# Attention and two MLPs: heads of a pair on alternate partitions, key buffers cleared whole, MLP outputs in thirds

**Profile.** The page is one execution under the profiler, slowest core; times in us unless marked ns, Lnnn a source line. Parts: engine busy times, 40 slices in busy tenths (PEclk is TensorE's granted clock), DMA queues, the critical chain, the costliest instruction groups (busy, mean ns, idle before and its releaser), DMA issues.

```text
span 613.5 us, 11498 instructions
## 1 busy us (share of the span) xinstructions
PE 605.0 (99%) x4438; PEld 563.4 (92%) x4438; DVE 368.0 (60%) x813; ACT 222.1 (36%) x508; POOL 280.6 (46%) x229
## 2 busy tenths in 40 slices
PE   8899999999999999999999999999999999999998
PEld 6699999999999999988989989989989989989987
DVE  7688495855846787836536636536446446446452
ACT  2588463523622654521421422332332322232210
POOL 4587944550550487962451461452352353350300
PEclk9899999999999999999999999999999999999999
DMA  8863020210110220120220110120120030010012
GB/s 259 246 205 107 32 70 2 69 69 2 69 69 2 69 69 1 70 70 1 68 70 2 69 68 1 56 83 1 46 92 2 16 119 4 2 70 1 0 52 103
DMA packets 15909, 36.92 MB, mean 60 GB/s; under 512 B 2032, under 2 KB 2544, under 8 KB 15856
## 3 DMA queue, kind: packets, MB, share of 16 engines
q1 hardware_dynamic: 15696, 35.91, 17.6%
q10 hardware_dynamic: 160, 0.30, 0.2%
HBM read 33.84 MB, written 2.36 MB: 59 GB/s over the span
## 4 chain that ended last, share of the span: by engine, by line
PE 96%; DMA 3%; SPq 1%; issue 0%; DVE 0%
PE ps L1359 31%; PE ps L1361 31%; PE ps L1360 31%; DMA k_buf<-in_k 3%; PE ps L1347 1%; PE ps L1302 1%; PE ps L1315 1%; SPq L394 0%; SPq L390 0%; PE ps L1294 0%; SPq L412 0%; DVE y L1093 0%; SPq L389 0%; SPq L427 0%
## 5 line engine op out<-in xcount | busy, mean ns | idle before, releaser
L1359 PE MATMUL ps<-xf_hi,wa_hi 128*128 128x288 f32 x672 | 199.4, 297 | 0.0
L1360 PE MATMUL ps<-xf_lo,wa_hi 128*128 128x288 f32 x672 | 198.3, 295 | 0.0
L1361 PE MATMUL ps<-xf_hi,wa_lo 128*128 128x288 f32 x672 | 197.6, 294 | 0.0
L547 POOL TENSOR_TENSOR wb_lo<-raw_b,wb_hi 128x512 fp32r<-128x512 f32 x48 | 61.1, 1304 | 180.3 <-ACT wb_hi L699 180.3
L1359 PEld LDWEIGHTS ps<-xf_hi,wa_hi 128*128 128x128 f32 x672 | 126.0, 187 | 0.9 <-ACT wa_hi L690 0.2
L1360 PEld LDWEIGHTS ps<-xf_lo,wa_hi 128*128 128x128 f32 x672 | 126.1, 188 | 0.5
L1361 PEld LDWEIGHTS ps<-xf_hi,wa_lo 128*128 128x128 f32 x672 | 126.5, 188 | 0.0
L1361 PE MATMUL ps<-wb_hi,h_lo 128*128 128x512 f32 (+1 forms) x292 | 113.0, 387 | 0.0
L1360 PE MATMUL ps<-wb_lo,h_hi 128*128 128x512 f32 (+1 forms) x292 | 113.0, 387 | 0.0
L1359 PE MATMUL ps<-wb_hi,h_hi 128*128 128x512 f32 (+1 forms) x292 | 112.8, 386 | 0.0
L1093 DVE SCALAR_TENSOR_TENSOR y<-ps,p_norm,y 128x512 f32<-128x512 f32 (+1 forms) x64 | 47.5, 742 | 102.3 <-PE ps L1361 102.3
(11 more groups left out here) (91 smaller groups left out, 782.6 us busy)
## 6 DMA issues: line engine op xcount, KB each, us to landing
raw_a<-in_wa SPq DMA_DIRECT2D x48, 256.0 KB, 3.5
raw_b<-in_wb SPq DMA_DIRECT2D x24, 512.0 KB, 4.1
q_buf<-in_q SPq DMA_DIRECT2D x8, 288.0 KB, 4.4
v_loc<-in_v_near SPq DMA_DIRECT2D x4, 512.0 KB, 4.8
result<-y SPq DMA_DIRECT2D x8, 256.0 KB, 2.0
k_buf<-in_k SPq DMA_DIRECT2D x14, 144.0 KB, 5.1
v_str<-in_v_far SPq DMA_DIRECT2D x4, 384.0 KB, 5.3
k_buf<-in_k ACTq DMA_DIRECT2D x2, 144.0 KB, 4.7
```

The source lines that it names most:

```text
L547: nc.gpsimd.tensor_tensor(wb_lo[:, :, cols], raw_b[:, :, cols], wb_hi[:, :, cols].bitcast(F32), ALU.subtract).then_inc(s_wb_lo, 1)
L1359: nc.tensor.matmul(dst, a_hi, b_hi, start=first, stop=False)
L1360: nc.tensor.matmul(dst, a_hi, b_lo, start=False, stop=False)
L1361: return nc.tensor.matmul(dst, a_lo, b_hi, start=False, stop=last)
```

**Timings so far.**

| | us |
|---|---|
| time, median of 3 (614.31 to 615.5) | 614.49 |
| time of the profiled execution | 615.25 |
| its span on the core | 613.5 |
| TensorE busy | 605.0 (99%) |
| VectorE / ScalarE / GpSimd busy | 368.0 / 222.1 / 280.6 |
| longest loads in the chain that ended last, all of keys: from 4.01, from 11.21, from 19.41 | 5.29, 7.25, 5.36 |
| DMA share and rate, 5 to 10 us | 1.02, 272 GB/s |
| DMA share and rate, 10 to 15 us | 1.01, 324 GB/s |

**Reference program.**

```python
# attention: batch 2, 8 heads, seq 576, head_dim 64; heads 0-3 local, 4-7 strided
scores = q @ k.T / sqrt(64)
mask_local = (rel >= 0) & (rel < 32)
mask_strided = (rel >= 0) & (pos_k % 32 == pos_q % 32)
x = softmax(where(mask, scores, -1e9)) @ v          # -> (1152, 512)
# MLP 1: w_in (512, 2048), w_out (2048, 512)
h = maximum(x @ w_in, 0); x = (h * h) @ w_out
# four experts: w1 (4, 512, 1024), w2 (4, 1024, 512)
out = sum_e p[:, e:e+1] * (maximum(x @ w1[e], 0) @ w2[e])
```

**Change tried.** Queries are laid out on the host so that the two heads' dimensions alternate by partition (head h on partitions h, h+2, ...), and each key load writes every second partition of its tile. Key buffers are cleared whole, 128 x 608, five of them by VectorE ahead of its other fills and one by GpSimd, and each of the first six key loads waits for its buffer's clearing; the first pair's second head is loaded by the sync queue and no more by ScalarE's. In blocks 2 to 5 of MLP 1 the outputs are computed in token thirds of 384: an even block makes two thirds (eight tiles), of which the second waits for the next block's first half of tokens, an odd block one third (four tiles).

```diff
+    WIDE = N // 3
...
+        def wide(t):
+            return 2 <= t < BLOCKS1 - 2
+        def y_count(t):
+            return KT if wide(t) and t % 2 else 2 * KT
...
         def y_place(t, i):
+            if wide(t):
+                third, dt = divmod(i, KT)
+                third += 2 * (t % 2)
+                return dt, third, slice(third * WIDE, (third + 1) * WIDE)
             if t == 0:
                 half, dt = divmod(i, KT)
             else:
                 dt, half = divmod(i, 2)
-            return dt, half
+            return dt, half, slice(t % 2 * CT + half * HT, t % 2 * CT + (half + 1) * HT)
...
+        def rows_of(at, h):
+            return kT[h:P:2, at, h, STRIDE:STRIDE + S]
...
                 sp.dma_start(qT[:, at, :], qt[b, pair, :, :]).then_inc(s_q_in[at], 16)
-                if n > 0:
-                    for h in range(2):
-                        d = slice(h * DH, (h + 1) * DH)
-                        sp.dma_start(kT[d, at, h, STRIDE:STRIDE + S], kt[b, pair, d, :]).then_inc(s_k_in[at], 16)
+                for h in range(2):
+                    if n + h > 0:
+                        if n == 0:
+                            sp.wait_ge(s_clear, 1)
+                        elif n < QK_BUFS:
+                            sp.wait_ge(s_edge, 2 * n + h)
+                        sp.dma_start(rows_of(at, h), kt[b, pair, h, :, :]).then_inc(s_k_in[at], 16)
...
+            nc.gpsimd.memset(kT[:, 0, 1, :], 0.0).then_inc(s_clear, 1)
             across_blocks(across[0], 4)
...
-                    act.wait_ge(s_b, b_count(2 * s - 1) + 2 * d + 2)
+                    act.wait_ge(s_b, b_count(2 * s - 1) + (d + 1) * y_count(2 * s - 1) // KT)
...
-            for h in range(2):
-                d = slice(h * DH, (h + 1) * DH)
-                nc.scalar.dma_start(kT[d, 0, h, STRIDE:STRIDE + S], kt[0, 0, d, :]).then_inc(s_k_in[0], 16)
+            act.wait_ge(s_edge, 1)
+            nc.scalar.dma_start(rows_of(0, 0), kt[0, 0, 0, :, :]).then_inc(s_k_in[0], 16)
...
             nc.vector.memset(ones[:, :].bitcast(F32), 1.0).then_inc(s_warm, 1)
+            for buf in range(QK_BUFS):
+                for h in range(2):
+                    if (buf, h) != (0, 1):
+                        nc.vector.memset(kT[:, buf, h, :], 0.0).then_inc(s_edge, 1)
             nc.vector.memset(raw_prob[:, :, :, KW:KW + 1], 1e-9).then_inc(s_fill, 1)
             nc.vector.memset(prob[:, :, :, LOCAL_GROUPS * KW:], 0.0).then_inc(s_fill, 1)
             nc.vector.memset(v_end[KW:P, :, :, :, :], 0.0).then_inc(s_fill, 1)
-            for buf in range(QK_BUFS):
-                for h in range(2):
-                    d, other = slice(h * DH, (h + 1) * DH), slice((1 - h) * DH, (2 - h) * DH)
-                    nc.vector.memset(kT[other, buf, h, :], 0.0).then_inc(s_edge, 1)
-                    nc.vector.memset(kT[d, buf, h, 0:STRIDE], 0.0).then_inc(s_edge, 1)
...
-                if n < QK_BUFS:
-                    pe.wait_ge(s_edge, 4 * (n + 1))
...
-                for i in range(2 * KT):
-                    dt, half = y_place(t, i)
+                for i in range(y_count(t)):
+                    dt, part, tok = y_place(t, i)
...
+                    if wide(t) and c == 0 and i == KT:
+                        pe.wait_ge(s_h_lo, tile_count(t + 1, C21, 1))
```

More of the change, by code:

```diff
@@ L191, in attention_then_mlps @@
         s_edge = sem("s_edge")
+        s_clear = sem("s_clear")
         s_fill = sem("s_fill")
@@ L330, in out_parts @@
             return [slice(0, D)]
+        def wide(t):
+            return 2 <= t < BLOCKS1 - 2
+        def y_count(t):
+            return KT if wide(t) and t % 2 else 2 * KT
         def y_tiles(t):
-            return 2 * KT * min(t, BLOCKS1)
+            return sum(y_count(i) for i in range(min(t, BLOCKS1)))
         def b_count(t):
             if moe1(t):
-                return 2 * KT * t
-            return 2 * KT * BLOCKS1 + (t - BLOCKS1) // 2 * TILES + t % 2 * EVEN_TILES
+                return y_tiles(t)
+            return y_tiles(BLOCKS1) + (t - BLOCKS1) // 2 * TILES + t % 2 * EVEN_TILES
         def products(t, k, u):
@@ L1071, in y_tile @@
             def y_tile(t, i):
-                dt, half = y_place(t, i)
+                dt, part, tok = y_place(t, i)
                 n = b_count(t) + i
-                tok = slice(t % 2 * CT + half * HT, t % 2 * CT + (half + 1) * HT)
                 dve.wait_ge(s_b, n + 1)
-                src = ps[:, BBANK + n % 2, 0:HT]
+                src = ps[:, BBANK + n % 2, 0:tok.stop - tok.start]
                 if t < 2:
@@ L1429, in outputs_of_block @@
                         pe.wait_ge(s_h_lo, 8)
-                    if c == 0 and half == 0:
+                    if wide(t) and c == 0 and i == KT:
+                        pe.wait_ge(s_h_lo, tile_count(t + 1, C21, 1))
+                    if c == 0 and part == 0:
                         pe.wait_ge(s_wb_hi, KT * s + dt + 1)
@@ L1434, in outputs_of_block @@
                         pe.wait_ge(s_y, n - 1)
-                    tok = slice(c * CT + half * HT, c * CT + (half + 1) * HT)
                     d = slice(dt * P, (dt + 1) * P)
                     for ft in range(FT):
-                        ins = three_passes(ps[:, BBANK + n % 2, 0:HT], wb_hi[:, ft, d], wb_lo[:, ft, d],
+                        ins = three_passes(ps[:, BBANK + n % 2, 0:tok.stop - tok.start], wb_hi[:, ft, d], wb_lo[:, ft, d],
                                            h_hi[:, ft, tok], h_lo[:, ft, tok], ft == 0, ft == FT - 1)
@@ L1506, in by_pairs, with alternating @@
         b, h, s, dh = a.shape
-        a = a.reshape(b, h // 2, 2, s, dh).transpose(0, 1, 2, 4, 3).reshape(b, h // 2, 2 * dh, s)
-        far = a[:, h // 4:].reshape(b, h // 4, 2 * dh, s // 32, 32).swapaxes(3, 4)
-        return np.concatenate([a[:, :h // 4], far.reshape(b, h // 4, 2 * dh, s)], axis=1)
+        a = a.reshape(b, h // 2, 2, s, dh).swapaxes(3, 4)
+        far = a[:, h // 4:].reshape(b, h // 4, 2, dh, s // 32, 32).swapaxes(4, 5)
+        return np.concatenate([a[:, :h // 4], far.reshape(b, h // 4, 2, dh, s)], axis=1)
+    def alternating(a):
+        b, pairs, two, dh, s = a.shape
+        return a.swapaxes(2, 3).reshape(b, pairs, two * dh, s)
     def values(v):
@@ L1538 @@
     near, last, far = values(inputs["v"])
-    laid_out = {"q": by_pairs(inputs["q"]), "k": by_pairs(inputs["k"]), "v_near": near, "v_last": last, "v_far": far,
+    laid_out = {"q": alternating(by_pairs(inputs["q"])), "k": by_pairs(inputs["k"]), "v_near": near, "v_last": last, "v_far": far,
                 "wa": np.concatenate([groups_a(inputs["moe_w_in"][None]), groups_a(inputs["moe2_w1"])]),
```

**Estimate beforehand.** It took TensorE's matmuls to bound the MLPs and the loads to bound the first 25 us: 614.5 - 1.3 (fewer matmuls) - 0.6 (start) - 0.6 (clock) = 612.0 us, range 609.6 to 613.8.

**Outcome.** The kernel needs nearly the same time, 0.34% less.

| | before | after |
|---|---|---|
| time, median (range), us | 614.18 (612.22 to 615.5, 10 runs) | 611.79 (610.51 to 616.07, 10 runs) |
| ratio, 95% interval | | 0.9966 (0.9951 to 0.9981) |
| profiled execution, us | 615.25 | 616.07 |
| its span on the core, us | 613.5 | 614.3 |
| its mean granted clock | 0.997 | 0.994 |

The change takes 614.18 - 611.79 = 2.4 us off. The profiled execution of after is the slowest of its ten, and its start must be read with that in mind: TensorE ran at half clock (1.2 GHz instead of 2.4) for 6.8 us of it, while the other nine had a mean granted clock of 1.000. "After" is the changed kernel, "before" the one it was made from.

The account below looks back on a forecast made before the run.

Parts of the forecast that it names:

- Fewer matmuls: MLP blocks 2 to 5: 384 matmuls become 288, so 96 x 13.3 ns = 1.3 us go, all on the path.
- No new wait in the MLPs: Odd MLP blocks shrink from 12.8 to 8.3 us; VectorE and ScalarE have time left, no new wait expected.
- Key loads faster on alternate partitions: First 25 us: 1.44 MB of keys at 324, not 272 GB/s, 0.8 us less; net 0.6 us off the start.
- The price of clearing first: Start: key loads wait for memsets (0.56 us each), the first starts about 0.9 us later; counted within the net 0.6 us.
- The strongest way to a slower kernel: Start: later loads pushed back 1 us, alternate partitions gain nothing, slow clock a microsecond longer; 615.2 us; slower given 0.06.
- Less half clock: After TensorE's key wait ending at 24.9 us: a shorter wait lowers the loss of clock, 0.6 us off.
- the loads' term: Start: faster key loads on alternate partitions less the cost of clearing first, net 0.6 us off.

Follow-up runs that it names:

- the attention part alone: Kernel before plus only alternate partitions, whole clearings and waits of the first key loads, MLP outputs in halves as before: 613.01 us, ratio 0.998 (0.9966 to 0.9993).

**Why the prediction was right.**

The main cause, outright: the kernel became 2.4 us faster (614.18 to 611.79 us, ratio 0.9966, 0.9951 to 0.9981), of which 1.0 us is MLP matmuls that are no longer there, and about 1.4 us is a shorter start. The alternate partitions are what shortens it: with them alone put back the kernel took 613.79 us, 1.6 to 2.0 us more than the whole change, and key loads took 4.4 us to land instead of 3.8. The forecast was 612.0 us within 609.6 to 613.8; the sum held, but one of its terms was not real and others were mis-sized, and that they made up for each other is luck.

- **Fewer matmuls: right in kind, a little too large.** The step took a fixed 13.3 ns off for each of 96 matmuls, 1.3 us. Measured were 1.0 us: from one and the same matmul near the end of attention to the end, profiles show 559.2 us without the thirds and 558.2 us with them. A matmul of 384 columns took 173.3 ns as the line through 288 and 512 columns says. The 288-column ones of the output blocks were cheaper than the 133.3 ns used: four tile additions of the kernel before follow each other from 145.78 to 150.56 us, 36 matmuls, 132.8 ns. 384 x 132.8 - 288 x 173.3 ns = 51.0 - 49.9 = 1.1 us.
- **No new wait in the MLPs: right.** The odd blocks were to shrink to 8.3 us. From 60 us to the end neither profile shows a wait of TensorE, and the tail is 1.0 us shorter against 1.1 us of matmul price.
- **Key loads faster on alternate partitions: right in kind, under-sized, and derived from a rate that did not come.** The forecast gave 0.6 us net: 0.8 us for a rate that was to rise from 272 to 324 GB/s from 5 to 10 us, less a price of clearing. With the attention part alone the kernel took 613.01 us against 614.38, 1.4 us less; with the whole change but the old partitions it took 613.79 us, about 1.8 us over what it should with the new ones (1.4 us in executions at full clock). But the rate in that stretch was 237, 279 and 293 GB/s in three profiles with alternate partitions, and 266 to 309 in five with neighbouring ones. What changed in all of them is the landing: 3.7 to 3.8 us after issue in the median, not 4.4 to 5.1, at a DMA share of 0.89 to 0.91 instead of 0.94 to 0.98 from 3 to 23 us. By themselves, in one execution, three stages of 14 key loads from two queues took 9.7 us (64 neighbouring partitions, halves in turn), 9.2 us (alternate) and 11.5 us (both queues on the same half); from one queue both layouts moved 228 to 230 GB/s. So loads in flight together that write the same half cost; that this is what the kernel lost is not shown, as its halves come in turn from one queue. The Trainium skill, "SBUF — State Buffer", section on the DMA port swizzle, says that a range of 64 neighbouring partitions reaches only 8 of SBUF's 16 DMA ports; the measured 228 GB/s of the third stage, against 272 on alternate partitions, agrees in direction. With the halves in turn the two queues together moved 277 GB/s.
- **The price of clearing first: small, as taken.** The step expected the first keys 0.9 us later and a small net loss. The first head's keys were issued 0.9 us later, the second head's at the same time to 0.1 us. The first scores did not start later: at 6.07, 6.60 and 6.88 us in three profiles of the new order, and at 5.92 to 6.82 us in four of the old. With clearing and waits but the old partitions, the start was 0.4 us longer by the medians and no longer in executions at full clock. The strongest way to a slower kernel, every load pushed back by 1 us, did not come.
- **Less half clock: the step that failed.** The prediction counted 0.6 us for TensorE running less at half clock behind its wait for keys. The profile of before had 3.4 us at half clock (a cost of 1.7 us), but only 4 of 51 further executions of that kernel had a mean clock of 0.997 or less. The kernel before with this wait filled by nine matmuls took 613.89 us, ratio 0.9993 (0.9982 to 1.0004), not the 1.7 us less. Nor did the change thin the falls out: 3 of 33 executions with alternate partitions had a mean of 0.997 or less, and 10 of 92 with neighbouring ones, the first profile of before not counted. One profile had been taken for the usual execution. The 0.8 us that the loads' term was short of (0.6 forecast, 1.4 measured) stood in for this and for the thirds' missing 0.3 us. (A mean clock of 1.000 says little of the first 10 us: in three of eight profiles the first pair's 36 score matmuls took 2.35 to 2.36 us, as long as at half clock, with the clock shown as 1.00.)

What stays open: the thirds alone took 612.47 and 612.9 us on two chips, 1.9 and 1.5 us less than before, though their tail is shorter by 1.0 us only. Their starts hold the same instructions as before's; the first interval (0.9955 to 0.998) allows no less than 1.2 us, the second (0.9957 to 0.9994) no less than 0.4, so whether those gained anything is not settled. It leaves the attention part's share open as well: 1.4 us alone, but 0.7 us beside the thirds on one chip (612.9 to 612.18).

**What to carry to other kernels.**

When loads bound a stage, look at which partitions those in flight together write: here loads onto 64 neighbouring partitions were better spread over all, which the contraction allows, as it takes any order of rows. Where one queue's issue was the limit, the layout made no difference. If TensorE never waits, the price of tiling is the number of matmuls times their fixed part, to be read from the starts of matmuls of two widths in the very stage. And before a loss of clock goes into a sum, see in the clocks of several executions whether it is there as a rule.

**What the runs showed of the hardware that was not expected.**

TensorE can stand still in the middle of a run of matmuls, with no semaphore and no data named. In the profiled execution of the changed kernel it did so for 1.33 us until 36.23 us, with the DMA engines 0.95 busy; in that with the partitions put back, this row of TensorE's timeline shows 0.86 us after 14 of 44 matmuls of one pair:

```profile
30.11 0.45 PE L1365 MATMUL ps<-probT,v_str 64*64 64x54 f32 x14
31.41 0.68 PE L1365 MATMUL ps<-probT,v_str 64*64 64x54 f32 x30 [0.86 <-issue]
```

The thirds alone show it in both profiles, after the same 14 matmuls, for 0.47 and 0.31 us; the kernel before and the other two profiles with alternate partitions do not. For 34 to 37 us of the changed kernel the view of DMA has:

```profile
q1 hardware_dynamic: 339, 0.92, 91.3%
q8 instruction: 1, 0.02, 1.9%
```

The one packet of the instruction queue moved between 34.0 and 34.9 us, just ahead of the stand; with the partitions put back none moved from 29 to 32 us. So late instructions are not shown, and the cause stays open. In the changed kernel's case 6.8 us at half clock followed, so that one stand of 1.33 us went with a loss of 4.7 us, twice the gain of the whole change.

With fourteen such loads alone, one queue issued a load of 64 rows every 0.63 us, which held 144 KB loads to 228 to 230 GB/s on either layout.

The granted clock in the profile can read 1.00 while TensorE runs at half speed: at 6.60 us of a profile of the changed kernel, 36 score matmuls took 2.36 us, as long as at half clock in the kernel before, where they take 1.29 us at full speed.
